# Attention and two expert layers in one kernel: state updates inside one attention block, their sums in other PSUM banks, four lower weight parts on VectorE

### What is the reference?

```python
# attention: B, H, S, D = 2, 8, 768, 48
for t in range(S):
    kt, vt, rt = k[:, :, t], v[:, :, t], r[:, :, t]
    cur = einsum('bhd,bhe->bhde', u[None] * kt, vt)
    y[:, :, t] = einsum('bhd,bhde->bhe', rt, state + cur)
    state = w[None, :, :, None] * state + einsum('bhd,bhe->bhde', kt, vt)
x = y.transpose(0, 2, 1, 3).reshape(1536, 384)

# experts: E, F = 4, 1024
p = domain_probs / (domain_probs.sum(-1, keepdims=True) + 1e-09)
out = sum(p[:, e:e + 1] * (maximum(x @ w1[e], 0.0) @ w2[e]) for e in range(E))

# second network: d_ff = 2048
h = out @ w_in
g = where(h > 0, h, exp(minimum(h, 0)) - 1)
result = g @ w_out
```

### What does the change do?

The sums of the state updates move to other banks: psW0 and psW1 up to unit 4, psA0 and psA1 behind. So `update` waits no longer for the evacuation of the unit before, and it moves: in units 0 to 3 in front of `local`, from unit 4 on between `local` and `output`. The part from the carried states becomes a function of its own, `carried`, behind both outputs; each of its four parts waits for the state that it reads, and `scores` of the next unit wait for all states of this one. In units 0 to 5 two matmuls with the identity add the two value terms, where GpSimd added them and one transpose followed. VectorE makes the lower parts of weight units 1, 3, 5 and 7 of the first group, GpSimd the others. VectorE's order within a unit changes, `queries` are made one unit earlier, units 1 and 2 are evacuated in one piece instead of two, the move of the first tail rows waits for the third evacuation instead of the first, and of three matmuls that keep TensorE busy in each of units 1 to 3 one stays.

```diff
+ADDED_BY_PE = 6
...
-        vv = sb("vv", [P, 2, 2, D2])
-        vq = sb("vq", [P, 2, 2, 2, HP])
+        vv = sb("vv", [P, 2, 2, 2, 2, HP])
...
-            split = 0 < u < GP or u % GP == GP - 1
+            split = u % GP == GP - 1
...
-            bank, at = (psY, TW) if not odd else (psW2[0], 0) if u <= LAG else (psA[0], LW)
+            bank, at = (psW2[odd], 0) if u <= LAG else (psA[odd], LW)
...
-                if f >= RAW:
-                    sp.wait_ge(w_done, f - RAW + 1)
+                old = f - RAW
+                if old >= U8:
+                    sp.wait_ge(w_done, old + 1)
+                elif old >= 0:
+                    sp.wait_ge(wodd_done if old % 2 else w_done, old // 2 + 1)
...
-                sp.wait_ge(xlo_done, GP * t + (GP - 1 if t else 1))
+                sp.wait_ge(xlo_done, GP * t + GP - 1)
...
+                if v >= 2:
+                    wait(pool, o_mm, 2 * v - 2)
                 for a in range(2):
                     nc.gpsimd.tensor_tensor(
-                        vv[:, a, :, :].rearrange("p c (h d) -> p (c h) d", d=D),
+                        vv[:, b, a, :, :, 0:D].rearrange("p c h d -> p (c h) d"),
                         rows(V_BEFORE if a else V_NOW, home(v)).rearrange("p c (h d) -> p (c h) d", d=D),
                         q[:, a, :, :].rearrange("p c h -> p (c h)").unsqueeze(2).broadcast_to([P, 4, D]),
                         ALU.mult).then_inc(vv_done, 1)
-                wait(pool, vv_done, 2 * v + 2)
-                if v >= 2:
-                    wait(pool, o_mm, 2 * v - 2)
-                nc.gpsimd.tensor_tensor(vq[:, b, :, :, 0:D].rearrange("p c h d -> p (c h) d"),
-                                        vv[:, 0, :, :].rearrange("p c (h d) -> p (c h) d", d=D),
-                                        vv[:, 1, :, :].rearrange("p c (h d) -> p (c h) d", d=D),
-                                        ALU.add).then_inc(vq_done, 1)
+                if v >= ADDED_BY_PE:
+                    wait(pool, vv_done, 2 * v + 2)
+                    now, old = [vv[:, b, a, :, :, 0:D].rearrange("p c h d -> p (c h) d") for a in range(2)]
+                    nc.gpsimd.tensor_tensor(now, now, old, ALU.add).then_inc(vq_done, 1)
...
-                for f in range(U8):
+                for f in range(0, U8, 2):
                     if WLO_UNIT[f] == v:
                         split(0, f)
+            wait(pool, wodd_done, U8 // 2)
+            pool.sem_inc(w_done, U8 // 2)
...
+            def split(f):
+                dve.wait_ge(whi_done, f + 1)
+                nc.vector.tensor_tensor(w_lo[:, f, :], raw[:, f % RAW, :], w_hi[:, f, :].bitcast(F32),
+                                        ALU.subtract).then_inc(wodd_done, 1)
...
+            queries(1)
+            for u in range(LAG):
+                if u:
                     evacuate(u - 1)
+                mask(2 * u)
+                mask(2 * u + 1)
+                states(u)
+                if u == 1:
+                    gates()
+                dots(u + 1)
+                keys(u + 2)
+                queries(u + 2)
+            for u in range(LAG, KS):
+                j = 2 * (u - LAG)
+                if u <= NU:
+                    evacuate(u - 1)
+                if j < U8:
+                    split(j + 1)
                 if u < NU:
                     mask(2 * u)
                     mask(2 * u + 1)
-                    states(u)
-                if u + 1 < NU:
-                    queries(u + 1)
                 t, r = divmod(u - LAG - 1, GP)
                 if t >= 0 and r == GP - 1:
                     sums(t)
-                for i in range(2):
-                    j = 2 * (u - LAG) + i
-                    if 0 <= j < JS:
-                        low_step(j)
-                    if i == 0 and u + 1 < NU:
-                        dots(u + 1)
                 if u + 2 < NU:
                     keys(u + 2)
-                if u == 1:
-                    gates()
+                if j < JS:
+                    low_step(j)
+                if u + 2 < NU:
+                    queries(u + 2)
+                if u + 1 < NU:
+                    dots(u + 1)
+                if u < NU:
+                    states(u)
+                if j < JS:
+                    low_step(j + 1)
...
             def update(u):
 
                 pe.wait_ge(ks_done, u + 1)
-                if u >= 1:
-                    pe.wait_ge(st_done, states_to(u - 1))
-                    pe.wait_ge(xlo_done, u)
                 if u > LAG:
-                    pe.wait_ge(am_done, 2 * u + 1)
+                    pe.wait_ge(am_done, 2 * u + 2)
                 for c in range(2):
                     for swap in range(2):
                         for i in range(2):
...
 
             def local(a):
                 u, c, t, g = chunk(a)
-                y = psY[:, c * CH:(c + 1) * CH]
+                y = even_odd(psY[:, c * CH:(c + 1) * CH])
+                v_now, v_old = [vv[:, u % 2, k, c, :, :].rearrange("p h d -> p (h d)") for k in range(2)]
                 if c == 0:
-                    pe.wait_ge(vq_done, u + 1)
-                    pe.wait_ge(st_done, states_to(u))
-                pe.matmul(even_odd(y), vq[:, u % 2, c, :, :].rearrange("p h d -> p (h d)"), ident[:, :],
-                          start=(c == 0), stop=False, is_transpose=True, skip_group_check=True)
+                    if u:
+                        pe.wait_ge(xlo_done, u)
+                    if u < ADDED_BY_PE:
+                        pe.wait_ge(vv_done, 2 * u + 2)
+                    else:
+                        pe.wait_ge(vq_done, u - ADDED_BY_PE + 1)
+                if u < ADDED_BY_PE:
+                    pe.matmul(y, v_now, ident[:, :], start=(c == 0), stop=False, skip_group_check=True)
+                    pe.matmul(y, v_old, ident[:, :], start=False, stop=False, skip_group_check=True)
+                else:
+                    pe.matmul(y, v_now, ident[:, :], start=(c == 0), stop=False, is_transpose=True,
+                              skip_group_check=True)
 
             def output(a):
                 u, c, t, g = chunk(a)
...
                     b = LV[l]
                     for hd in range(2):
                         rows = slice(HB * hd, HB * (hd + 1))
-                        mm = pe.matmul(second(y[HP * hd:HP * hd + D, :], b),
-                                       vl[home(u)][rows, (l * 2 + c) * D:(l * 2 + c + 1) * D],
-                                       am[rows, a % 2, l * HB:(l + 1) * HB],
-                                       start=False, stop=(l == 0 and part(u, 2 * c) == 0),
-                                       skip_group_check=True)
-                if c == 0:
-                    pe.wait_ge(r0_done, u + 1)
-                for i in range(2):
-                    s = part(u, 2 * c + i)
+                        pe.matmul(second(y[HP * hd:HP * hd + D, :], b),
+                                  vl[home(u)][rows, (l * 2 + c) * D:(l * 2 + c + 1) * D],
+                                  am[rows, a % 2, l * HB:(l + 1) * HB],
+                                  start=False, stop=False, skip_group_check=True)
+
+            def carried(u):
+
+                g = u % GP
+                pe.wait_ge(r0_done, u + 1)
+                for i in range(PARTS):
+                    s, c = part(u, i), i // 2
+                    y = psY[:, c * CH:(c + 1) * CH]
                     if s:
+                        if i:
+                            pe.wait_ge(st_done, states_to(u, i - 1))
                         for hd in range(2):
                             rows = slice(HP * hd, HP * hd + D)
-                            mm = pe.matmul(y[rows, SC * i:SC * (i + 1)], st[rows, g, s % (PARTS + 1), :],
-                                           r0[rows, u % 2, c * CH + SC * i:c * CH + SC * (i + 1)],
+                            mm = pe.matmul(y[rows, SC * (i % 2):SC * (i % 2 + 1)], st[rows, g, s % (PARTS + 1), :],
+                                           r0[rows, u % 2, SC * i:SC * (i + 1)],
                                            start=False, stop=True, skip_group_check=True)
-                mm.then_inc(o_mm, 1)
+                    if i % 2:
+                        mm.then_inc(o_mm, 1)
...
-                    pe.wait_ge(w_done, f + 1)
+                    pe.wait_ge(wodd_done if f % 2 else w_done, f // 2 + 1)
...
                 second_step(j - 2)
                 if tile_start:
                     second_step(j - 1)
+                    first_step(j)
                 else:
                     first_step(j)
-                if u < NU:
-                    update(u)
-                if 0 < u < LAG:
-                    keep_warm(LW)
-                    keep_warm(LW // 2)
-                if tile_start:
-                    first_step(j)
-                else:
                     second_step(j - 1)
                 first_step(j + 1)
                 if u < NU:
...
                         pe.wait_ge(gate_step, 4)
```

(26 more changed lines are left out.)

### Where does the old version spend its time?

How to read it: one execution, slowest core, us unless ns; L and a number is a source line. 1 busy time by engine, 2 the same in 40 slices (tenths; PEclk the granted TensorE clock), 3 DMA queues, 4 the chain that set the end, 5 groups by cost and what they waited for, 6 DMA issues and landing times.

```text
span 711.0 us, 14575 instructions
## 1 busy us (share of the span) xinstructions
PE 699.2 (98%) x5731; PEld 596.4 (84%) x5731; DVE 337.8 (48%) x797; ACT 174.2 (24%) x306; POOL 201.0 (28%) x256
## 2 busy tenths in 40 slices
PE   8899999999999999999999999999999999999998
PEld 5699999999998888888888888888878888788886
DVE  6876676767422233141314142432465455645454
ACT  1231111111133111231111321213342324422232
POOL 8797565545434000350000420003500003400000
PEclk9999999999999999999999999999999999999999
DMA  8836643444154000140000320001400002001011
GB/s 227 233 116 191 204 113 101 129 134 121 38 183 130 0 0 0 44 133 0 0 0 0 88 88 0 0 0 37 140 1 1 0 0 66 22 1 44 1 43 44
DMA packets 26398, 47.53 MB, mean 67 GB/s; under 512 B 4160, under 2 KB 15728, under 8 KB 26224
## 3 DMA queue, kind: packets, MB, share of 16 engines
q1 hardware_dynamic: 26352, 46.89, 22.4%
HBM read 43.31 MB, written 2.38 MB: 64 GB/s over the span
## 4 chain that ended last, share of the span: by engine, by line
PE 95%; DVE 3%; ACT 1%; issue 1%; POOL 0%; DVEq 0%
PE psW L806 11%; PE psW L808 10%; PE psW L807 10%; PE psH L806 8%; PE psH L807 8%; PE psH L808 8%; PE psA L808 6%; PE psA L807 6%; PE psA L806 6%; PE psY L863 4%; PE psY L808 4%; PE psY L806 4%; PE psY L807 4%; PE psA L839 4%; PE psY L875 1%; PE psY L850 1%
## 5 line engine op out<-in xcount | busy, mean ns | idle before, releaser
L407 POOL TENSOR_TENSOR w_lo<-raw,w_hi 128x768 fp32r<-128x768 f32 x48 | 90.2, 1894 | 351.7 <-ACT w_hi L699 351.7
L806 PE MATMUL psW<-h_hi,w_hi 128*128 128x512 f32 (+1 forms) x384 | 138.2, 360 | 1.9 <-DVE h_lo L668 1.9
L808 PE MATMUL psW<-h_hi,w_lo 128*128 128x512 f32 (+1 forms) x384 | 134.1, 349 | 0.0
L807 PE MATMUL psW<-h_lo,w_hi 128*128 128x512 f32 (+1 forms) x384 | 134.0, 349 | 0.0
L806 PE MATMUL psH<-x,w_hi 128*128 (+1 forms) x324 | 111.3, 344 | 0.0
L807 PE MATMUL psH<-x,w_hi 128*128 (+1 forms) x324 | 110.8, 342 | 0.0
L808 PE MATMUL psH<-x,w_lo 128*128 (+1 forms) x324 | 110.7, 342 | 0.0
L806 PEld LDWEIGHTS psW<-h_hi,w_hi 128*128 128x128 f32 x384 | 72.3, 188 | 15.0 <-issue 2.7
L808 PEld LDWEIGHTS psW<-h_hi,w_lo 128*128 128x128 f32 x384 | 72.4, 188 | 9.4
L807 PEld LDWEIGHTS psW<-h_lo,w_hi 128*128 128x128 f32 x384 | 72.4, 188 | 9.2
L628 DVE SCALAR_TENSOR_TENSOR h_lo<-psA,h_hi 128x512 fp32r<-128x512 f32 x36 | 24.9, 692 | 102.1 <-ACT h_hi L721 102.1
(11 more groups left out here) (112 smaller groups left out, 1014.5 us busy)
## 6 DMA issues: line engine op xcount, KB each, us to landing
raw<-in_w_units SPq DMA_DIRECT2D x48, 384.0 KB, 3.1
arena<-in_rows SPq DMA_DIRECT2D x20, 288.0 KB, 2.8
arena<-in_v_l SPq DMA_DIRECT2D x20, 240.0 KB, 3.6
arena<-p_scratch SPq DMA_DIRECT2D x1, 2304.0 KB, 8.6
out<-acc SPq DMA_DIRECT2D x9, 256.0 KB, 2.1
arena<-in_k_t SPq DMA_DIRECT2D x20, 112.0 KB, 2.0
arena<-in_r_t SPq DMA_DIRECT2D x20, 112.0 KB, 2.5
arena<-in_rows SPq DMA_DIRECT2D x40, 48.0 KB, 2.8
```

Of the source, the lines that this page charges most:

```text
L407: nc.gpsimd.tensor_tensor(w_lo[:, f, :], raw[:, f % RAW, :], w_hi[:, f, :].bitcast(F32), ALU.subtract).then_inc(w_done, 1)
L806: pe.matmul(o, a_hi, b_hi, start=start, stop=False, skip_group_check=True)
L807: pe.matmul(o, a_hi, b_lo, start=False, stop=False, skip_group_check=True)
L808: return pe.matmul(o, a_lo, b_hi, start=False, stop=stop, skip_group_check=True)
```

### How long did it take before?

| | us |
|---|---|
| time, median of 3 runs (lowest to highest) | 712.65 (711.77 to 713.32) |
| time of the profiled execution | 712.83 |
| its span in the profile | 711.0 |
| TensorE busy | 699.2 (98%) |
| TensorE weight loads busy | 596.4 (84%) |
| VectorE busy | 337.8 (48%) |
| GpSimd busy | 201.0 (28%) |
| ScalarE busy | 174.2 (24%) |
| TensorE in the chain of waits that ended last | 95% of the span |

### What happened to the run time?

The kernel now needs 0.56% more time.

| | before | after |
|---|---|---|
| time, median (lowest to highest), us | 712.07 (711.77 to 713.32) | 715.28 (714.74 to 716.80) |
| span of the profiled execution, us | 711.0 | 713.0 |
| TensorE busy, us | 699.2 | 701.1 |
| VectorE busy, us | 337.8 | 346.1 |
| GpSimd busy, us | 201.0 | 192.0 |

The ratio is 1.0056, with a 95% interval of 1.0043 to 1.0069: the changed kernel is slower by 0.6%, about 4 us (the medians differ by 3.2 us). Faster by 4.3 us was forecast. The two profiled executions differ by only 2.0 us: that of before took 712.83 us, near the top of its times, and that of after 714.74 us, the lowest of its own.

What follows compares the result with a forecast made beforehand. The tensor engine was taken to end the kernel, with the vector engine setting the pace in units 0 to 3. Terms -3.3 - 4.0 + 1.0 + 2.0 = -4.3 us took 712.65 us to 708.3 us, range 704.0 to 713.5.

Steps and rivals of the forecast that it cites:

- a shorter lead: Units 0 to 3: two vector engine waits before evacuations go and two evacuations are halved, about 3.3 us less.
- a cheaper update: The 20 units from 4 on: update leaves its place between two wide matmuls, about 0.2 us less each, 4.0 us in all.
- two matmuls for a transpose: Units 4 and 5: two f32 matmuls replace one transpose, 0.5 us more in each, 1.0 us.
- state updates that come late in four units: Carried waits for its own unit's state updates; 0.5 us stall in each of four units with sums ahead, 2.0 us.
- The state updates start when update ends, and two outputs cover them: Before carried: the last state update ends 1.3 us after update gives way; two outputs, 0.76 us or less each, just cover that.
- The strongest counter-case of the prediction: Every unit: states about 0.7 us late behind queries and dots, 14 us of stalls, about 720 us; slower had 0.15.

### Why was the prediction wrong?

The forecast was 708.3 us from a sum of -3.3 (a shorter lead) - 4.0 (a cheaper update) + 1.0 (two matmuls for a transpose) + 2.0 (state updates that come late in four units). Measured were 715.28 us, ratio 1.0056 (1.0043 to 1.0069). The main cause is that the change put two waits on VectorE in front of TensorE: the states of a unit behind an instruction that waits for GpSimd, worth 4.9 us, and the lower part of a weight unit that GpSimd blocked, worth 2.2 us. With both taken away the changed kernel took 0.9948 (0.9927 to 0.9968) of the time before, -3.7 us, close to the -4.3 us of the sum. That closeness is in part luck. In the profiled executions the scores of unit 4 then start 1.7 us earlier than before, where the sum's terms give 3.0 us up to there, and units 5 to 22 take 2.6 us less, where they give 1.1 us. And one of the two edits, requesting the rows first, gave the kernel before 1.8 us too.

**The lead gets 3.3 us shorter: right in mechanism, but a term was left out.** The last evacuation before the expert work ended at 31.46 instead of 36.29 us, 4.8 us earlier; in the profiled execution of another kernel with the lead of before it ended at 34.78 us, so up to 1.5 us of this may be scatter. Then VectorE made the lower part of weight unit 1, which the prediction didn't price at all. That instruction takes 0.95 us where GpSimd pauses. Here GpSimd ran one operation behind the other until 34.87 us, the instruction took 4.20 us from 31.49 us on, and ended 0.8 us after GpSimd stopped:

```profile
30.24 1.82 POOL L411 TENSOR_TENSOR w_lo<-raw,w_hi 128x768 fp32r<-128x768 f32 x1
32.00 0.60 POOL L422 TENSOR_TENSOR rk<-acc 128x192 f32<-128x192 f32 x1
...
34.21 0.66 POOL L441 TENSOR_TENSOR arena<-lead_rk,pw 112x256 f32<-112x256 f32 x1
39.59 0.97 POOL L451 TENSOR_TENSOR vv<-acc,q 128x192 f32<-128x192 f32 x2 [4.71 <-DVE q L519]
```

TensorE waited 1.8 us for it, after 1.9 us for the tail rows, and then ran at 1.2 instead of 2.4 GHz: the nine matmuls of that step took 2.1 us instead of 1.07, and local, at 1.70 us instead of 0.88, gave 0.8 us more. The tail rows came 1.2 us after the evacuation. So the 4.8 us were spent, and the scores of unit 4 started 1.07 us later than before. With GpSimd made to wait until VectorE had its lower part, the instruction took 1.38 us, the clock stayed at 1.00 and the scores of unit 4 started at 37.88 us instead of 42.00; the kernel took 713.51 us, 0.31% less than the changed one. That a later GpSimd makes the kernel faster shows that it was blocking.

The Trainium skill's page "SBUF — State Buffer", section "SBUF: two separate sides", says that a VectorE instruction with two SBUF inputs and a GpSimd operation that reads SBUF share a port pair as an exclusive lock, and that the one that comes second is blocked fully. The trace agrees that each can block the other: VectorE lost 4.20 - 0.95, about 3.3 us, and GpSimd's product at 42.84 us, which met the next such VectorE instruction (42.96 us), took 1.53 us instead of 0.60. It does not bear out that the one that starts second is the one that waits: by the trace that product had started 0.12 us first, and VectorE's 4.20 us lasted through six GpSimd operations in a row, five of which started after it. With GpSimd held back, a later subtraction did get in behind one operation (1.83 us).

**The update costs 0.2 us less beside small matmuls: right, and too small.** An undisturbed unit fell from 8.10 to 7.77 us, 0.33 us. Over 20 units that would be 6.6 us instead of the 4.0 us in the sum.

**Two matmuls for a transpose cost 0.5 us more in units 4 and 5: right.** At the full clock local took 0.88 us against 0.31.

**The state updates start when update ends, and two outputs cover them: this step failed.** It was to cost 2.0 us, in the four units with sums alone. The prediction took VectorE to be free at that moment in all but four units, and allowed 0.5 us in those. In unit 5 that is so, VectorE waits for update:

```profile
47.46 0.55 DVE L519 TENSOR_REDUCE q<-rk 128x8 f32<-128x384 f32 x1
49.12 1.17 DVE L544 SCALAR_TENSOR_TENSOR st<-st,pw,psA 112x48 f32<-112x48 f32 x4 [1.12 <-PE psA L844]
```

In the ten units from 9 to 21 that have no sums, dots itself waits 0.57 to 1.17 us for GpSimd's products, and the states stand behind it on the same engine:

```profile
121.72 0.55 DVE L519 TENSOR_REDUCE q<-rk 128x8 f32<-128x384 f32 x1 [0.77 <-POOL rk L426]
122.19 0.20 DVE L541 COPY st<-psA 112x48 f32<-112x48 f32 x1
122.42 0.86 DVE L544 SCALAR_TENSOR_TENSOR st<-st,pw,psA 112x48 f32<-112x48 f32 x3
```

Products wait for rows, the rows are requested behind keys and receptances whose buffer GpSimd frees, and that turn took 8.3 us, more than TensorE's 7.77. Units 8 to 22 took 8.21 us each, together 123.21 - 15 x 7.77 = 6.7 us more than undisturbed ones, as much as the whole gain of the update's new place. Of this 1.9 us fell in the four units with sums, close to the 2.0 us in the sum; the other 4.8 us had no term. Two edits that have nothing in common each gave most of that back. With the rows requested first the kernel took 710.6 us, 0.69% less than the changed one, and undisturbed units 7.7 to 7.9 us. With the states put ahead of dots it took 711.81 us, 0.60% less. So it takes both, the late products and the states behind dots. The strongest counter-case of the prediction, states late behind queries and dots, named the place at 0.7 us per unit and 720 us, though not the wait for GpSimd; it deserved more than the 0.15 that slower had.

**The request for rows did not bind the kernel before in the same way.** There the states stood ahead of dots on VectorE, and in unit 5 they ended at 46.17 us, 1.2 us before the outputs began. So dots could wait, by the list of waits before (us in total, times, longest), almost without TensorE waiting; in unit 8 it did, 0.47 us:

```profile
DVE q L514 <- POOL rk L422: 29.2, 19, 2.4
```

With the rows requested first the kernel before gained 0.25% (ratio 0.9975, 0.9962 to 0.9988), 1.8 us, of which the trace shows 0.5 us in the units and leaves the rest open.

### What carries over to other kernels?

When an update moves next to the code that uses it, the slack between them goes; list everything that stands ahead of it on its in-order engine, and ask what each of those waits for, because a wait that cost nothing before now reaches the bottleneck. A loop of engines and DMA that runs a little faster than the bottleneck is invisible in the page, and becomes the bound as soon as the bottleneck's own work per unit is cut below it; measure its period (here 8.0 us beside 8.1) before cutting, and do not take it for a constant (7.97 to 8.30 us in three kernels here). When element-wise work moves from GpSimd to VectorE, look at what GpSimd does at that moment, not only at the lengths of both.

### What did the runs show of the hardware that was not expected?

- A VectorE subtraction of two SBUF tensors (128x768) took 4.20 us beside an unbroken row of GpSimd operations and 0.95 us in a pause: it did not get its turn between them, and two other kernels with the same lead showed 4.18 us. In the kernel in which GpSimd was held back, a later one did get its turn behind one operation, in 1.83 us. What decides isn't shown.
- Behind two waits of TensorE of 1.9 and 1.8 us its granted clock was at the lower level (0.50 to 0.51) from 35.7 to 41.0 us. Behind a single wait of 2.16 us it stayed at 1.00 in one execution, and behind one of 2.14 us it was 0.50 from 33 to 36 us in that of another kernel.
